# Sparse attention and two expert layers on one core: q and k loaded in 512-byte pieces, weight units 6 to 8 at other places and times

**Profile.** The page is one execution under the profiler, slowest core; times in us unless marked ns, Lnnn a source line. Parts: engine busy times, 40 slices in busy tenths (PEclk is TensorE's granted clock), DMA queues, the critical chain, the costliest instruction groups (busy, mean ns, idle before and its releaser), DMA issues.

```text
span 381.0 us, 8650 instructions
## 1 busy us (share of the span) xinstructions
PE 349.9 (92%) x2918; PEld 250.2 (66%) x2918; DVE 183.9 (48%) x592; ACT 169.0 (44%) x436; POOL 215.0 (56%) x422
## 2 busy tenths in 40 slices
PE   6698999999888998889999999999999999999980
PEld 5466677777654443455777777777777767777760
DVE  2788888888562200484462725326227217262210
ACT  2577688887341110162453636236226326362320
POOL 4776777777601050016167777576768765757741
PEclk9999999999999999899999999999999999999995
DMA  9999899999999999992779788697868784423432
GB/s 170 226 259 320 233 263 296 261 306 349 363 402 393 397 397 394 397 384 80 219 220 249 198 228 226 192 249 173 243 161 247 174 248 144 62 30 42 49 51 34
DMA packets 71993, 88.87 MB, mean 233 GB/s; under 512 B 41632, under 2 KB 42128, under 8 KB 71952
## 3 DMA queue, kind: packets, MB, share of 16 engines
q1 hardware_dynamic: 66464, 79.84, 64.4%
q0 software_dynamic: 5200, 8.49, 16.0%
q10 hardware_dynamic: 288, 0.00, 0.0%
HBM read 77.33 MB, written 10.99 MB: 232 GB/s over the span
## 4 chain that ended last, share of the span: by engine, by line
PE 73%; DMA 7%; ACT 7%; issue 6%; DVE 3%; POOL 2%; DVEq 1%; ACTq 0%
PE y_bank L1655 26%; PE y_bank L1658 13%; DMA weight_ring<-in_moe_w 6%; ACT arena L809 5%; PE h_banks L1644 5%; PE y_bank L1306 4%; PE h_banks L1512 4%; PE h_banks L1394 4%; PE bank L1580 3%; PE y_bank L1549 3%; PE h_banks L1306 3%; PE bank L1306 3%; POOL arena L634 2%; PE bank L1426 2%; PE bank L1429 2%
## 5 line engine op out<-in xcount | busy, mean ns | idle before, releaser
L1655 PE MATMUL y_bank<-w_hi,hT_hi 128*128 128x512 f32 x224 | 90.8, 405 | 0.8 <-ACT hT_hi L894 0.8
L1257 DVE SCALAR_TENSOR_TENSOR hT_lo<-h_banks,hT_hi 128x512 fp32r<-128x512 f32 x56 | 38.5, 690 | 109.6 <-ACT hT_hi L894 109.2
L1655 PE MATMUL y_bank<-w_lo,hT_hi 128*128 128x512 f32 x224 | 87.7, 392 | 0.0
L894 ACT ACTIVATE hT_hi<-h_banks 128x512 fp32r<-128x512 f32 x56 | 33.3, 598 | 104.9 <-PE y_bank L1658 52.4
L570 POOL TENSOR_TENSOR turn_mark<-turn_mark 128x1 f32<-128x1 f32 x135 | 43.8, 327 | 38.5 <-DMA out_rows<-arena,add_row 13.1
L634 POOL TENSOR_TENSOR arena<-arena,row_inv 128x512 f32<-128x512 f32 (+1 forms) x48 | 48.9, 1041 | 23.4 <-DVE row_inv L1074 23.4
L1658 PE MATMUL y_bank<-w_hi,hT_lo 128*128 128x512 f32 x224 | 60.1, 390 | 0.0
L809 ACT ACTIVATE arena<-arena,neg_max 128x256 f32<-128x256 f32 (+1 forms) x96 | 45.9, 479 | 20.2 <-DVE neg_max L1061 20.2
L731 POOL DMA_INDIRECT out_rows<-arena,add_row x28 | 45.3, 1616 | 14.3 <-issue 13.7
L1655 PEld LDWEIGHTS y_bank<-w_hi,hT_hi 128*128 128x128 f32 x224 | 43.6, 195 | 11.4 <-issue 3.5
L1658 PEld LDWEIGHTS y_bank<-w_hi,hT_lo 128*128 128x128 f32 x224 | 42.0, 188 | 9.2
(11 more groups left out here) (202 smaller groups left out, 510.2 us busy)
## 6 DMA issues: line engine op xcount, KB each, us to landing
weight_ring<-in_moe_w SPq DMA_DIRECT2D x15, 2048.0 KB, 12.8
weight_ring<-in_moe_w SPq DMA_DIRECT2D x24, 1024.0 KB, 5.6
arena<-in_moe_w SPq DMA_DIRECT2D x5, 2048.0 KB, 12.9
arena<-in_q SPq DMA_DIRECT2D x16, 192.0 KB, 4.5
arena<-in_k SPq DMA_DIRECT2D x16, 192.0 KB, 5.2
arena<-in_v SPq DMA_DIRECT2D x8, 384.0 KB, 4.8
out_rows<-zero_row SPq DMA_DIRECT2D x2, 1536.0 KB, 10.9
out_rows<-arena,add_row POOLq DMA_INDIRECT x28, 4.9
```

What stands on the lines that cost most here:

```text
L894: nc.scalar.activation(hidden_of(hT_hi, half), h_banks[half][:, :, 0:FR], ACT.Relu).then_inc(h_hi_stored[half], 1)
L1257: vec.scalar_tensor_tensor(hidden_of(hT_lo, half), h_banks[half][:, :, 0:FR], 0.0, hidden_of(hT_hi, half), ALU.max, ALU.subtract).then_inc ...
L1655: mm(y_of(i), hT_hi[:, n, :], w[e % 2][:, n, :], start=(n == 0 and w is w_hi), stop=False)
```

**Old kernel.**

- median of 3 runs: 382.09 us (381.75 to 382.22)
- profiled execution, its own time: 382.79 us
- its span: 381.0 us
- PE, DVE, ACT, POOL busy: 92%, 48%, 44%, 56%
- moved: 88.87 MB, mean 233 GB/s
- packets: 71993, of them 41632 under 512 bytes

**Reference program.**

```
# q, k, v: (2, 8, 768, 64) f32; x: (1536, 512); E = 8, F = 1024, 32 slots (4 for each expert)
scores = q @ k.T / 8 + alibi bias;  keep = (col < n_global) | (0 <= row - col < n_local)   # 8, 96
x = softmax(where(keep, scores, -1e9)) @ v, heads side by side
# layer 1 (soft): every expert works on 4 slots, mixes of all tokens
logits = x @ phi
slot_out[e] = relu((softmax(logits, axis=0).T @ x)[e] @ w1[e]) @ w2[e]
x = softmax(logits, axis=1) @ slot_out
# layer 2: top 2 of 8 experts for each token, noisy gate
out[n] = sum over its two experts of weight * relu(x[n] @ w1[e]) @ w2[e]
```

**Modification.** A row of q or k is 64 floats, 256 bytes. Now two neighbouring rows, 2p and 2p+1, go to partition p together, in one piece of 512 bytes, and both heads of a pair go in one request. A block of 128 rows by two heads therefore no longer lies as one 128 by 128 square: TensorE turns each head's 64 columns by a multiplication of its own, and writes every second column of the result. Bias rows of heads 0 to 5 and 6, 7 are laid apart, and the arena is ordered anew, so that unit 6 needs only the last q and k turned, unit 7 the scores of the last pair but one, the first half of unit 8 the heads of the last pair but one, its second half all heads. Units 0 to 5 come after the first six pairs' steps without a gap; the zero rows go in two halves, behind units 5 and 9.

```diff
-    QK_DMAS, V_DMAS = 16 * 4, 16
+    QK_DMAS, V_DMAS = 16 * 2, 16
...
-        bias8 = view(H, BCOLS)
+        bias_low = view(H - 2, BCOLS)
+        qT[0], kT[0], v_own[0], v_win[0] = view(S), view(QB, WIN), view(2, QB, HD), view(2, QB - 2, HD)
...
-            return 2 if n > 2 * E + RING2 else 1
+            return 2 if n > 2 * E + RING2 or n == EARLY + 2 else 1
...
                 for n, t in enumerate((q, k)):
-                    for h in range(2):
-                        sp.dma_start(raw_qk[p % 2][n][:, :, h * HD:(h + 1) * HD],
-                                     t[b, 2 * hp + h].rearrange("(i p) d -> p i d", p=P)).then_inc(qk_loaded[p % 2], 16)
+                    sp.dma_start(raw_qk[p % 2][n].rearrange("p h (j i) d -> p (h j) (i d)", i=2),
+                                 t[b, 2 * hp:2 * hp + 2].rearrange("h (j p i) d -> p (h j) (i d)", p=P, i=2)
+                                 ).then_inc(qk_loaded[p % 2], 16)
...
-                    if h:
+                    if h and n == EARLY + 2:
+                        sp.wait_ge(heads_ready, UPB * B)
+                    elif h:
...
-            UNIT_AFTER = [p for p in range(-1, NPAIR - 2) if p != PAIRS - 1]
+            def write_zeros(part):
+                sp.wait_ge(zeros_made, 1)
+                first, end = part * TT // 2, (part + 1) * TT // 2
+                sp.dma_start(out[0:N]...[:, first:end, :], zero_row...).then_inc(rows_zeroed, 16)
+            UNIT_AFTER = range(-1, EARLY - 1)
...
-            sp.wait_ge(heads_ready, UPB * B - QB)
+            write_zeros(0)
             sp.wait_ge(qk_transposed, 3 * NPAIR)
...
+                if n == EARLY + 1:
+                    sp.wait_ge(logits_ready, 2 * (UPB * B - QB))
                 if n == EARLY + 2:
-                    sp.wait_ge(heads_ready, UPB * B)
+                    sp.wait_ge(heads_ready, UPB * B - QB)
                 if n == EARLY + DURING:
+                    write_zeros(1)
                     sp.wait_ge(part_ready, 1)
...
                 for c, (t, i) in enumerate(blocks):
-                    last = transpose(o[:, c * P:(c + 1) * P], raw_qk[s][t][:, i, :])
+                    pair = o[:, c // 2 * 2 * P:(c // 2 + 1) * 2 * P].rearrange("p (n i) -> p i n", i=2)
+                    for h in range(2):
+                        last = mm(pair[h * HD:(h + 1) * HD, c % 2, :], raw_qk[s][t][:, h, i, :], ident[:], start=True, stop=True)
                 last.then_inc(qk_transposed, 1)
```

More of the change, by code:

```diff
@@ L67, in attention_two_moe_layers @@
     DURING = 4
+    EARLY_HALF = 5
     RING2 = 4
@@ L150, in view, with bias_of @@
             return a
-        raw_qk = [[view(QB, P) for _ in range(2)] for _ in range(2)]
+        raw_qk = [[view(2, QB, HD) for _ in range(2)] for _ in range(2)]
         v_own, v_win, qT, kT = [[None, None] for _ in range(4)]
-        v_own[0], v_win[0], qT[0], kT[0] = view(2, QB, HD), view(2, QB - 2, HD), view(S), view(QB, WIN)
-        bias8 = view(H, BCOLS)
-        assert GENERAL_AT <= top[0] - 2 * BCOLS
+        bias_low = view(H - 2, BCOLS)
+        qT[0], kT[0], v_own[0], v_win[0] = view(S), view(QB, WIN), view(2, QB, HD), view(2, QB - 2, HD)
+        assert top[0] >= EARLY_HALF * UNIT // 2
+        general_from = top[0]
         prob = [view(2, WIN) for _ in range(NB)]
         probT = [view(2, 2, P) for _ in range(2)]
-        general_end = top[0]
-        v_win[1], v_own[1], qT[1], kT[1] = view(2, QB - 2, HD), view(2, QB, HD), view(S), view(QB, WIN)
+        v_win[1] = view(2, QB - 2, HD)
+        bias_high = view(2, BCOLS)
+        general_end = X_AT - QB * WIN - S - 2 * QB * HD
+        top[0] = general_end
+        v_own[1], qT[1], kT[1] = view(2, QB, HD), view(S), view(QB, WIN)
+        def bias_of(h):
+            return bias_low[:, h, :] if h < H - 2 else bias_high[:, h - H + 2, :]
         assert B > 1
@@ L166, in attention_two_moe_layers @@
         rel, col, penalty = [view(BCOLS) for _ in range(3)]
-        top[0], limit[0] = GENERAL_AT, general_end
+        top[0], limit[0] = general_from, general_end
         rel_all = view(S)
@@ L176, in attention_two_moe_layers @@
         probT_all = view(QB, P)
-        q_block = view(P)
+        q_block = sb("q_block", [P, P])[:, :]
         tmp_all, far_all, bias_all = logit_all, prob_all, loc_all
@@ L392, in bias_cols @@
             return (0, P) if i == 0 else (P, WIN) if i == 1 else (P + WIN, WIN)
-        ZERO_AFTER = (PAIRS - 1, NPAIR - 4)
         slot_rows = nc.dram_tensor("slot_rows", (N, ROW), F32).ap()
@@ L485, in _ @@
             load_v(1)
-            UNIT_AFTER = [p for p in range(-1, NPAIR - 2) if p != PAIRS - 1]
-            assert len(UNIT_AFTER) == EARLY
+            def write_zeros(part):
+                sp.wait_ge(zeros_made, 1)
+                first, end = part * TT // 2, (part + 1) * TT // 2
+                sp.dma_start(out[0:N].rearrange("(n p) d -> p n d", p=P)[:, first:end, :],
+                             zero_row[:].unsqueeze(1).to_broadcast([P, end - first, DM])).then_inc(rows_zeroed, 16)
+            UNIT_AFTER = range(-1, EARLY - 1)
             for p in range(-1, NPAIR - 2):
@@ L499, in _ @@
                     load_unit(UNIT_AFTER.index(p))
[L500 to L506, removed]
                 if p < 0:
@@ L713, in _ @@
             pool.wait_ge(tables_ready, 1)
-            pool.wait_ge(rows_zeroed, 16 * len(ZERO_AFTER))
+            pool.wait_ge(rows_zeroed, 2 * 16)
             def tile(i, k, j=None):
@@ L962, in make_bias @@
             def make_bias(h):
-                vec.scalar_tensor_tensor(bias8[:, h, :], rel, -SLOPES[h] / SCALE, penalty, ALU.mult, ALU.add).then_inc(bias_made, 1)
+                vec.scalar_tensor_tensor(bias_of(h), rel, -SLOPES[h] / SCALE, penalty, ALU.mult, ALU.add).then_inc(bias_made, 1)
             def store_counts():
@@ L1034, in _ @@
                             assert own_steps[0] == ROUND, own_steps
+                vec.memset(credit[:, 2:3], 0.0).then_inc(logits_ready, 2 * (UPB * B - QB))
             with vec.Else():
@@ L1062, in logits @@
                             out=prob[u % NB][:, h, off:], in0=score_bank(u, h)[:, off:WIN],
-                            in1=bias8[:, 2 * pp + h, n0:n0 + nb], scale=-SCALE, scalar=3.0e38,
+                            in1=bias_of(2 * pp + h)[:, n0:n0 + nb], scale=-SCALE, scalar=3.0e38,
                             op0=ALU.add, op1=ALU.min, accum_out=neg_max[:, u % 2, h:h + 1]).then_inc(logits_ready, 1)
```

**Predicted.** It took DMA, never idle until about 168 us, and TensorE, pacing attention from 50 to 90 us, as the bounds: 382.1 - 2.7 (end-of-layer-1 waits) + 0.5 (turning, net) = 379.9 us, range 377.6 to 382.8.

**After the run.** The kernel now needs 3.8% more time.

The changed kernel takes 396.46 us (median of 4 runs, 395.3 to 400.6), the kernel before 382.15 us (4 runs); the ratio is 1.0381 (95% interval 1.0344 to 1.0418). The forecast was 379.9 us, a little faster than before; the kernel became slower instead.

The account below looks back on a forecast made before the run.

Parts of the forecast that it names:

- 0.07 us for a half-width product: TensorE turning q and k: 24 half-width products a pair at 0.07 us each, instead of 12 full ones at 0.11 us.
- 0.3 us a pair: Attention on TensorE: extra cost of half-width turning, about 0.3 us a pair, partly paid back by earlier first loads.
- the pairs that TensorE bounded before: Attention: the slower turning was to cost 1 us in all, over only the pairs that TensorE bounds.
- The forecast's rival: Turning: products writing every second column take 0.11 us each, adding 1.3 us a pair, ending near 384.6 us; slower 0.16.
- first loads that come earlier: Start of kernel: earlier first loads partly pay back the turning's 1 us; cost and gain enter the sum as +0.5.
- The gain that was forecast: End of layer 1 and routing: larger packets let late units land earlier, about 2.7 us off the end.
- The 173 GB/s: Loads of q, k and v in 256-byte rows: at this rate 6.3 MB of q and k take about 36 us.
- 10 to 18 us: DMA time of q and k: the estimated saving from halving the packets, most of which cannot reach the end.
- the queue is empty when unit 10 is asked for: Weight queue near 115 us: with it empty, unit 14 lands near 143 instead of 147 us, later units also 4 earlier.
- the 28 us of the forecast: Layer 1 weights: unit 10 waits until near 115 us, and unit 14 lands near 143 us.
- The waits for the last units of layer 1: Before the last two products of layer 1: waits of 1.37 and 0.56 us go, with filler about 2.7 us in all.
- The wait for unit 18: Behind the routing: unit 18 no longer holds its product back at 168 us; no separate size given.

**Why the kernel became slower and the forecast was wrong.**

**The main cause is TensorE's own work.** Rows 2p and 2p+1 in one partition mean that the two heads of a block are no longer neighbouring columns, so each is turned by a float32 multiplication of its own, a half-width product. With this alone, put into the kernel before with its loads and layout kept, the span grew from 381.0 to 389.0 us and attention ended 8.9 us later, of 15.9 us with the whole change; the ratio to the kernel before was 1.0163 (1.0058 to 1.0268). Where TensorE sets the pace, a pair of heads went from 10.37 to 11.76 us, the figure of the changed kernel.

The forecast took 0.07 us for a half-width product, from rows in which the products of probabilities and v stand with a count of four and 0.37 and 0.22 us. That count was read as products. In this trace a float32 multiplication stands as two records, a float32 transposition as one: the turning of 8 pairs has 352 + 32 = 384 records for 8 x 24 products. The trace of the kernel before showed the same, with 160 + 192 = 352 records for the 176 products of probabilities and v. A half-width product in the turning thus takes 1.02 / 8 = 0.13 us, against 0.11 us for a full-width transposition, and there are 24 instead of 12. This is the failed step: 0.3 us a pair was forecast, 1.4 us was measured. The Trainium skill, TensorEngine Tiling (Array Packing), Gotcha 2: Feature Incompatibilities, says that column tiling excludes transpose mode for float32 inputs. The trace agrees as far as it goes: the half-width turning stands with two records a product, as other float32 multiplications do, and no run here shows a half-width transposition.

The pace also reached further than forecast. The forecast counted the pairs that TensorE bounded before; the slower turning lengthened earlier ones too. From one request for the next q to the following one it was 10.9, 11.1, 12.0, 11.0 and 10.4 us before, and 13.1, 12.2, 12.2, 11.9 and 11.8 us with half-width turning as the only change. The first pair's turning also stands ahead of the first softmax (1.0 us of the 8.9; another 0.5 us there is q and k landing later in that execution). The forecast's rival had nearly the right price a product (0.11 us), but for another reason, the writing to every second column; with adjacent columns a group of eight took the same 1.02 us.

**The second part, 4.9 us, is code that never runs.** The turning also stands in TensorE's branch for other counts, which is skipped; there it grew from 24 transpositions to 48 multiplications, 72 records more as the trace counts them. With 36 filler multiplications (72 records) in that branch of the kernel before, and nothing else changed, TensorE stood still for 5.8 us and the span grew by 4.9 us. With that branch of the changed kernel cut back, 4.6 us of the span came back. The forecast didn't have this term at all. That a longer skipped branch delays the code behind it is shown; that the time goes into fetching code is argued from the traces, not shown. In every kernel a 16 KB packet on an instruction queue lands 3 to 4 us after the counts. In the two kernels with the longer branch TensorE starts only about 3 us behind it (it lands between 11.1 and 11.4 us in the changed kernel, and TensorE starts at 14.0 us); in the others TensorE was already running when it came.

```profile
q8 instruction: 1, 0.02, 29.2%
```

The line is the changed kernel's, for 11.1 to 11.4 us: packets, MB, share of the DMA engines. The Trainium skill, Runtime: NRT & Kernel Launch, Instruction fetch mechanics, says that a taken branch to code outside the window already fetched has to wait for a DMA. The late start here, 6.5 us after the counts landed instead of 1.9 us, agrees.

**The third, 2.2 us, is the loads' own.** The later of the two counts that decide on the branch lands 6.2 us after its request instead of 3.8 us. ScalarE requests it while Sync requests q and k. In kernels with full-width turning (which leave out that the heads land in their places) it took 6.31 us beside 512-byte pieces (in requests twice as large) and 4.03 us beside 256-byte ones; attention ended 2.2 us apart. The forecast had a small gain here, first loads that come earlier; the first k landed at 7.5 us, no earlier than before, when the first turning waited for it until 7.3 us.

The three add up: 8.9 + 4.9 + 2.2 = 16.0 us, beside the measured 15.9 us by which attention ends later. That they meet so closely is partly luck. In each of the first two, 0.5 us is loads that landed later in that execution (the counts at 5.60 and 5.65 us instead of 5.15), and the 0.7 us by which attention ended later with full-width turning and 256-byte pieces stands in none of the three. The shares also come from one profiled execution of each kernel: by the times of all executions, half-width turning alone cost 6.3 us (2.2 to 10.3) and the longer skipped branch alone 3.3 us (1.9 to 4.8). So the sizes are rough, though the 1.4 us a pair stand in every pair where TensorE sets the pace.

**The gain that was forecast hardly came.** That fewer, larger packets save DMA time was right, but the saving was put too high. The 173 GB/s from which the forecast priced q and k was a mean over 0 to 10 us, with a start in which nothing moved. From 5 to 9 us the loads moved at 229 GB/s before and at 302 in the changed kernel, by which the 6.3 MB cost 27 and 21 us: about 7 us saved, an estimate, instead of 10 to 18. And the requests wait for attention's steps, so the saved time turned into idle engines during attention (DMA share 0.52 from 90 to 100 us, against 1.01 before), and the forecast's step "the queue is empty when unit 10 is asked for" failed. Unit 6 can be asked for only once the last q and k are turned (103.4 us), and units 6 to 9 and the second half of the zero rows then fill the time until unit 10 is asked for (130.6 us): the product that takes unit 14 started 31 us after that request, not the 28 us of the forecast. The waits for the last units of layer 1 shrank from 1.37 and 0.56 us to 0.28 and 0.52 us. The wait for unit 18, which the forecast had going away, stayed: 1.14 us, against 1.10. Behind attention the kernel is 1.9 us shorter instead of 2.7 us. Not even that belongs to the loads alone: with half-width turning as the only change this part was 0.9 us shorter already, perhaps because a longer attention leaves the queue more time, and with full-width turning it was 0.9 us shorter with 512-byte pieces and 0.3 us with 256-byte ones. With full-width turning and 256-byte pieces the new places and order of units took 1.000 (0.998 to 1.002) of the time of before, so they neither cost nor gave anything that can be measured.

It stays open why the kernel with full-width turning and 512-byte pieces took 387.7 us in the median, when its profiled execution took 384.88 us. The longer executions had a lower granted clock, 0.963 to 0.972 against 0.978, but in which stretch is not on record.

**What to carry to other kernels.**

Before pricing an operation from a trace, count its records against the program: here one float32 multiplication was two records, and an operation that looked cheaper cost more. Before pricing a load from a mean rate, leave out the stretch in which nothing moved. Look also at what a change adds to code that does not run: here a longer skipped branch cost several microseconds. A layout that saves DMA time is paid by whoever has to read it, so price the reader first, above all where it is the engine that sets the pace. In a queue whose requests wait for compute, saved transfer time turns into idle time unless the requests can go out earlier too.

**What the hardware showed that was not expected.**

- 36 multiplications in a branch that is not taken delayed the code behind it, when the branch was passed while the first loads were under way: TensorE started 6.8 us after the counts that decide on the branch had landed, instead of 2.1 us.
- In the changed kernel TensorE stood idle from 6.4 to 14.0 us, and from 10 to 18 us it was granted half of its clock, 1.2 GHz (0.50); the first group of 16 records then took 1.97 us instead of 1.02.
- A 1 KB load took 6.2 us instead of 3.8 us beside larger pieces: the rate of all loads rose (302 GB/s instead of 229, from 5 to 9 us), and the small load came later.
